# One small subtraction per chunk, moved from GpSimd into the vector engine's sequence

### Which function is being tuned?

```
def _moe_ref(x, w_in, w_out):          # x: 4608 x 512, w_in: 512 x 2048, w_out: 2048 x 512
    h = x @ w_in
    g = h - np.tanh(h)
    return (g @ w_out).astype(np.float32)

def reference(...):
    attn_out = _attn_ref(q, k, v)      # 8 x 8 x 576 x 64
    x = ...                            # heads gathered: 4608 x 512
    x = _moe_ref(x, w_in, w_out)
    return _moe2_ref(x, ...)           # 8 experts, 512 -> 1024 -> 512
```

### Which lines change?

The subtraction that makes `g_lo` of chunk s - 1 is taken out of GpSimd's program and put into the vector engine's activation of chunk s, between line 1093 (h - tanh) and line 1095 (the product). Operands, shapes and the semaphore that it signals are the same. The vector engine's wait for `g_hi` comes with it. GpSimd keeps its other work.

```diff
             dve.wait_ge(s_ready, done(m, s))
             V.scalar_tensor_tensor(g, g, SQ_REST, h, ALU.add, ALU.mult).then_inc(poly_step, 1)
             V.tensor_tensor(h, h, th[:], ALU.subtract).then_inc(diff_done, 1)
+            if within(m, s, -1):
+                dve.wait_ge(ghi_ready, done(m, s, -1))
+                V.tensor_tensor(g_lo[:, (s - 1) % 3], gs[:, (s - 1) % 2], g_hi[:, (s - 1) % 3].bitcast(F32),
+                                ALU.subtract).then_inc(glo_ready, 1)
             dve.wait_ge(poly_step, done(m, s))
             V.tensor_tensor(g, g, u, ALU.mult).then_inc(poly_ready, 1)
...
-        def lo(m, s):
-
-            if within(m, s, -1) and not (isinstance(m, int) and m * SUPER + s == NCH):
-                pool.wait_ge(ghi_ready, done(m, s, -1))
-                G.tensor_tensor(g_lo[:, (s - 1) % 3], gs[:, (s - 1) % 2], g_hi[:, (s - 1) % 3].bitcast(F32),
-                                ALU.subtract).then_inc(glo_ready, 1)
...
-        startup("POOL", part, lambda c: lo(0, c), None, embeddings)
+        startup("POOL", part, lambda c: None, None, embeddings)
 
         def slot(m, s):
-            mm_, s2 = m + (s + 2) // SUPER, (s + 2) % SUPER
-            lo(mm_, s2)
             attention("POOL", m, s, part)
```

### Where does the old version spend its time?

One profiled execution on the slowest core, in us unless ns is written; L12 is line 12 of the kernel. 1 busy time (PEld: TensorE's weight loads), 2 busy tenths in 40 slices (PEclk: granted clock), 3 DMA queues, 4 the chain that ended last, 5 costly groups with the idle time before them and its releaser, 6 DMA issues.

```text
span 1414.0 us, 24151 instructions
## 1 busy us (share of the span) xinstructions
PE 1393.7 (99%) x8560; PEld 1240.5 (88%) x8560; DVE 908.6 (64%) x1778; ACT 727.3 (51%) x1512; POOL 397.5 (28%) x352
## 2 busy tenths in 40 slices
PE   7999999999999999999999999999999999999998
PEld 5888888888888888888888888888899898898896
DVE  7996788886688988678888767675333233432341
ACT  6876576765666676667666565663022122221230
POOL 4422343432244442325343323221100101101001
PEclk9999999999999999999999999999999999999999
DMA  9638021221011222002121000211522213331001
GB/s 238 173 74 282 1 74 32 68 51 49 2 48 34 59 59 51 24 1 55 45 74 26 23 1 28 89 55 51 186 102 67 83 46 119 142 105 66 18 19 36
DMA packets 132039, 97.49 MB, mean 69 GB/s; under 512 B 106808, under 2 KB 112696, under 8 KB 131648
## 3 DMA queue, kind: packets, MB, share of 16 engines
q1 hardware_dynamic: 125936, 76.83, 19.6%
q0 software_dynamic: 5824, 18.92, 3.7%
q10 hardware_dynamic: 144, 0.07, 0.0%
HBM read 76.88 MB, written 28.39 MB: 74 GB/s over the span
## 4 chain that ended last, share of the span: by engine, by line
PE 93%; DVE 3%; DMA 1%; ACT 1%; issue 1%; POOL 1%; SPq 0%; POOLq 0%; DVEq 0%; ACTq 0%
PE ps L612 24%; PE ps L613 23%; PE ps L614 23%; PE ps L836 14%; PE ps L706 2%; PE ps L728 1%; PE ps L805 1%; PE ps L712 1%; PE ps L717 1%; PE ps L748 1%; DMA scratch<-yrow,dest 1%; PE ps L698 1%; PE ps L669 0%; DMA q_sb<-q 0%; DVE wo_lo L1243 0%
## 5 line engine op out<-in xcount | busy, mean ns | idle before, releaser
L1533 POOL TENSOR_TENSOR g_lo<-gs,g_hi 128x384 fp32r<-128x384 f32 x191 | 194.5, 1018 | 566.7 <-ACT g_hi L917 566.5
L612 PE MATMUL ps<-x_hi,wi_hi 128*128 128x384 f32 x768 | 277.5, 361 | 0.0
L613 PE MATMUL ps<-x_lo,wi_hi 128*128 128x384 f32 x768 | 259.9, 338 | 0.0
L614 PE MATMUL ps<-x_hi,wi_lo 128*128 128x384 f32 x768 | 259.8, 338 | 0.0
L905 ACT ACTIVATE usq<-ps 128x384 f32<-128x384 f32 x192 | 94.1, 490 | 281.6 <-PE ps L614 281.1
L613 PE MATMUL ps<-wo_lo,g_hi 128*128 128x512 f32 x570 | 226.6, 398 | 0.0
L612 PE MATMUL ps<-wo_hi,g_hi 128*128 128x512 f32 x570 | 225.4, 395 | 0.0
L614 PE MATMUL ps<-wo_hi,g_lo 128*128 128x512 f32 x570 | 224.9, 395 | 0.0
L1092 DVE SCALAR_TENSOR_TENSOR gs<-gs,ps 128x384 f32<-128x384 f32 x192 | 105.8, 551 | 142.1 <-ACT gs L912 140.8
L1095 DVE TENSOR_TENSOR gs<-gs,usq 128x384 f32<-128x384 f32 x192 | 171.8, 895 | 0.0
L612 PEld LDWEIGHTS ps<-x_hi,wi_hi 128*128 128x128 f32 x768 | 144.2, 188 | 5.9 <-issue 0.3
(11 more groups left out here) (240 smaller groups left out, 2617.2 us busy)
## 6 DMA issues: line engine op xcount, KB each, us to landing
w_raw<-w SPq DMA_DIRECT2D x10, 2048.0 KB, 8.7
scratch<-pad_d SPq DMA_DIRECT2D x8, 1156.5 KB, 18.3
v_sb<-v SPq DMA_DIRECT2D x60, 144.0 KB, 3.4
xrow<-scratch SPq DMA_DIRECT2D x8, 1028.0 KB, 5.4
k_sb<-k SPq DMA_DIRECT2D x56, 144.0 KB, 3.2
q_sb<-q SPq DMA_DIRECT2D x56, 144.0 KB, 3.0
in_raw<-w_in SPq DMA_DIRECT2D x8, 512.0 KB, 5.3
out_raw<-w_out SPq DMA_DIRECT2D x8, 512.0 KB, 6.0
```

Source lines behind the costliest of these rows:

```text
L612: mm(out_, a_hi, b_hi, start=first, stop=False)
L613: mm(out_, a_hi, b_lo, start=False, stop=False)
L614: return mm(out_, a_lo, b_hi, start=False, stop=last)
L1533: G.tensor_tensor(g_lo[:, (s - 1) % 3], gs[:, (s - 1) % 2], g_hi[:, (s - 1) % 3].bitcast(F32), ALU.subtract).then_inc(glo_ready, 1)
```

### What were the times without the change?

| what | value |
|---|---|
| profiled execution, time | 1415.92 us |
| span of the profile | 1414.0 us |
| TensorE (PE) busy | 1393.7 us (99%) |
| TensorE weight load (PEld) busy | 1240.5 us (88%) |
| vector engine (DVE) busy | 908.6 us (64%) |
| ScalarE (ACT) busy | 727.3 us (51%) |
| GpSimd (POOL) busy | 397.5 us (28%) |
| mean granted TensorE clock | 0.998 |
| chain that ended last | PE 93%, DVE 3%, DMA, ACT, POOL and issue 1% each |

### What was expected?

The prediction took TensorE to bound the kernel and summed 2.7 + 1.4 - 0.6 = +3.5 us, for 1422.2 us, with 1417.5 to 1427 in 8 of 10 cases.

### What happened to the run time?

The edit cost 0.88% of the run time.

The changed kernel took 1430.74 us (median of 4 runs, 1429.80 to 1431.38) against 1418.32 us for the kernel before (4 runs): a ratio of 1.0088, 95% interval 1.007 to 1.0105, or 12.4 us more by the medians.

What follows compares the result with a forecast made beforehand.

Steps and rivals of the forecast that it cites:

- TensorE bounds the kernel; the question is whether the low part comes later than it is asked for: Where the change acts: TensorE is busy for 99% of the span and makes 93% of the chain.
- The product behind it falls from 0.895 to about 0.55 us: Vector engine's product after the new operation: without GpSimd's subtraction beside it, 0.895 us in the mean becomes about 0.55.
- The operation costs 0.55 us, the net load is 0.1 us a chunk: Vector engine: the added subtraction takes about 0.55 us, partly regained by the product, leaving some 0.1 us a chunk.
- In the steady chunks nothing should change, there are 1.4 us to spare: Steady chunks: low part ready near 604.6, second product starts at 605.97, so 1.4 us are left and nothing is lost.
- The start-up loses 2.7 + 1.4 = 4.1 us: Start-up, vector engine behind ScalarE: 2.7 us for a late low part plus 1.4 us for its queue pushed back.
- the 2.7 us for the late low part: Start-up, chunk 11: low part would come at 96.65, while TensorE took it at 93.95, 2.7 us too late.
- the 1.4 us for the queue pushed back: Start-up: inserted operations delay the vector engine 0.47 us for each of a dozen chunks, less regained time: 1.4 us more.
- 0.6 us come back at the end of the network: End of the network: the last low part but one comes some 0.6 us earlier, a gain.
- The strongest way to the other side: Start-up loses under 1 us as weight splits and products shrink, steady chunks lose small waits: about 1417 us; no separate chance.

Runs made afterwards that it cites:

- the run with the wait: Changed kernel, with GpSimd's two operations on q in the loop waiting until the vector engine has made that slot's low part: 1423.03 us.

### Why was the prediction too low: the loop's loss was put at nothing?

The direction was right (3.5 us slower forecast, 12.4 measured), the range ended at 1427 and the kernel took 1430.7. By the end of the network the profiled execution was 14.8 us behind that of the kernel before: 6.8 us from the start-up, which the prediction put at 4.1, 8.6 us from the loop over the steady chunks, which it put at nothing, less 0.6 at the end.

**The main cause.** With the low part `g_lo` on the vector engine, it meets GpSimd's two operations on the attention's q (1.47 us each). An operation of the vector engine with two SBUF inputs that is held up by one of these ends 0.40 to 0.43 us after it, however early it started itself: `g_lo` took 1.15 and 1.74 us instead of 0.55 at chunks 29 and 30. In two pairs of chunks of each round of 48 the vector engine works back to back and is behind, and TensorE waits for `g_lo`: 8.6 us in the loop. This has two parts. At the first chunk of a pair (3.3 us over the loop) the collision was there before the change too, at the same point of the program; then it lengthened the vector engine's product, which had time, while GpSimd had made `g_lo` already. At the second (5.1 us) GpSimd's subtraction did a thing that no line of the code says: it stood ahead of the operation on q and waited for `g_hi`, so this began 4.1 to 4.3 us after its input was ready; without it, it begins 0.2 to 0.7 us after its input, just when the vector engine's `g_lo` is due. With GpSimd's operations on q held back until the low part was made, and all low parts still on the vector engine, the loop lost 0.8 us and the kernel took 1423.03 us, 5.7 above before instead of 12.4. With them cut down to 1 of 64 columns and nothing held, the loop lost 0.7 us.

**Step by step.**

- *"TensorE bounds the kernel; the question is whether the low part comes later than it is asked for."* Right. With TensorE's matmuls on the low part put last, so that it wants it some 1.4 us later, the loop's loss fell from 8.6 to 1.2 us.
- *"The product behind it falls from 0.895 to about 0.55 us."* Right: 0.556 us.
- *"The operation costs 0.55 us, the net load is 0.1 us a chunk."* Mis-sized where it mattered: 0.625 us in the mean, 119 us in all, where 191 operations without collisions took 106 us. The net load, 31.4 us over 192 chunks, is 0.16 us a chunk; the 13 us beyond sit in 33 of the 191 operations.
- *"In the steady chunks nothing should change, there are 1.4 us to spare."* This is the step that failed: the loop over the steady chunks lost 8.6 us. The 1.4 us were read from one slot in which the vector engine waits for ScalarE. In the slots around chunks 29, 30, 45 and 46 of each round of 48 it works back to back and nothing was to spare; the spare time was read in none of them, and the new operation was costed from one that ran alone at the end of the network, not beside GpSimd's operations on q.
- *"The start-up loses 2.7 + 1.4 = 4.1 us."* Too low, 6.1 us measured (6.8 with what was there at chunk 0). With the operations on q held back in the start-up too it was 4.3 us, which is close to the sum, but by luck: the 2.7 us for the late low part were 1.8 us of waiting at the chunk they were read from (chunk 11) and some 1.7 us in all, and the 1.4 us for the queue pushed back were 2.7 us. The collisions, 1.7 us, were not in it.
- *"0.6 us come back at the end of the network."* Right: in the changed kernel the difference fell from 15.45 us at the last steady chunk to 14.82 us at the last matmuls with `g_lo` (968.46 against 953.64).
- *The strongest way to the other side, under 1 us in the start-up because the weight splits shrink.* There was little to shrink: only 3 of the 16 splits of 128x1024 took 1.96 to 2.02 us before, the others 1.20 to 1.28, and after the change all take 1.21 to 1.25. The 16 operations more in a queue without gaps outweigh that: about 2.7 us stay even where neither collisions nor lateness of `g_lo` count.

**How much is load, how much is place.** My first explanation, that only the lateness of `g_lo` costs, fell. The kernel before with the same subtraction doubled on the vector engine took 1457.0 us, 38.7 more, though TensorE nowhere in the loop waited for `g_lo`: with GpSimd's subtraction kept, the vector engine was busy for 114 us more, against 31 us in the changed kernel. With GpSimd's subtraction narrowed to 8 columns the doubled operation still cost 14.5 us, at other places: TensorE waited for the attention's results. That run had 30 us more on the two operations than the changed kernel, so it shows that a load somewhat larger costs as much, and not what the change's own load costs. The vector engine thus has little room around the attention's work, though it is busy for only 64% of the span before; the change's own load costs the loop no more than the 0.7 to 0.8 us that stayed with the collisions gone.

**A version that gives the loss back.** Low parts of chunks 0 to 15 on GpSimd, all others on the vector engine, GpSimd's operations on q held until the low part of their slot is made: 1415.76 us against 1417.37 us for the kernel before on the same chip, ratio 0.9992, interval 0.9983 to 1.0001. That beats the changed kernel clearly and isn't told apart from the kernel before. Taking GpSimd's subtraction almost away and adding nothing didn't make the kernel faster either (1418.39 against 1416.49 us); TensorE hardly waited for `g_lo` before the change.

### What carries over to other kernels?

Before an operation is taken off an engine, ask what it was in front of: an operation that waits also holds back those behind it, and the ones set free may collide with what the other engine needs most. Ask too what is lengthened already at the place where it is put: a collision that cost nothing there costs once something urgent stands in it. Price a moved operation in the slot where its engine is latest and beside the neighbours it will have there, not where it happens to run alone, and read the spare time from the worst slot of a round rather than from a typical one. Laying the starts of one repeated instruction of both traces side by side shows whether a loss is spread or sits in a few slots.

### What did the runs show of the hardware?

- An operation of the vector engine with two float32 inputs in SBUF that is held up by a GpSimd operation reading SBUF ends 0.40 to 0.43 us after GpSimd's instruction, whatever its own start: GpSimd done at 306.01, 447.35 and 188.90 us, the vector engine at 306.43, 447.77 and 189.33. Alone a 128x384 one takes 0.55 us; the longest beside GpSimd in the changed kernel took 1.83 us.
- Operations of the vector engine with one input in SBUF and one in PSUM are not held up: in the kernel before, 187 of the 192 `gs<-gs,ps` and 186 of the 192 `ps<-ps,th` overlapped with GpSimd operations, and none took more than 0.56 us.
- It works both ways: the operation on q of GpSimd takes 1.47 us alone and 1.64 to 1.80 us where the vector engine got in first, in the kernel before and in the run with the wait.
- A small GpSimd operation is no cheap neighbour: 128x8 in place of 128x384 brought it from 1.02 to 0.22 us, and the product beside it only from 0.895 to 0.793 us in the mean: the next, longer GpSimd operation moved up into its place and held 51 of the 192 products, to 1.55 us for the most part.
